# Four pads and a moved small buffer shift TensorE's moving operands by 256 bytes against its loaded ones

### What is the reference?

```python
q_rot, k_rot = (rotate(q), rotate(k))
scores = scale * np.matmul(q_rot, k_rot.transpose(0, 1, 3, 2))
scores = scores - np.max(scores, axis=-1, keepdims=True)
attn = np.exp(scores)
attn = attn / (np.sum(attn, axis=-1, keepdims=True) + 1e-09)
x = np.matmul(attn, v)              # then rearranged to 2304 tokens x 512
h = x @ w_in                        # 512 -> 2048
sp = np.where(h > 20.0, h, np.log1p(np.exp(np.minimum(h, 20.0))))
y = (h * np.tanh(sp)) @ w_out       # 2048 -> 512
```

### What was edited?

Only the places of buffers in SBUF change; no instruction is added, removed or put in another order. `sum_late` moves to the front, which shifts `win_hi`, `win_lo`, `wout_lo` and `id_f` by 160 bytes. Unused tensors are put in five places: ahead of `x_raw`, `xb_h`, `xb_l` (96 bytes); ahead of the attention's buffers and `wout_hi` (256 bytes); ahead of `v_st`; ahead of `gh` and `gl`; and ahead of `t_lo` (256 bytes each).

```diff
+        sum_late = both("sum_late", [P, 9, PAIRS - EARLY])
         win_hi = both("win_hi", [P, KC, DF], F32R)
...
         id_f = both("id_f", [P, P])
-        sum_late, rec_late = both("sum_late", [P, 9, PAIRS - EARLY]), both("rec_late", [P, 9, PAIRS - EARLY])
+        rec_late = both("rec_late", [P, 9, PAIRS - EARLY])
         rt = [both("rt_early", [9 * EARLY, P]), both("rt_late", [9 * (PAIRS - EARLY), P])]
 
 
+        both("below_x", [P, 24])
         early = ExitStack()
...
+        both("below_wide", [P, 64])
         one = ExitStack()
...
         pt = sb1("pt", [P, 2, NT, S])
+        sb1("below_v", [P, 64])
         v_st = sb1("v_st", [P, 2, NT, D])
...
         s_sb = sb2("s_sb", [P, 2, 3, HALF_T])
+        sb2("below_gates", [P, 64])
         with ExitStack() as early_h:
             h_first = early_h.enter_context(nc.sbuf_tensor("h_first", [P, CHUNKS * TB], F32))
         gh = sb2("gh", [P, 2, 7, HALF_T], F32R)
         gl = sb2("gl", [P, 2, 7, HALF_T], F32R)
+        sb2("below_tables", [P, 64])
         with ExitStack() as early_sums:
             t_raw = early_sums.enter_context(nc.sbuf_tensor("t_raw", [P, SEVEN, 3, HALF_M], F32))
         t_lo = sb2("t_lo", [P, SEVEN, 3, HALF_M], F32R)
```

### What does the profiler show before the change?

How to read it: one execution, slowest core, us unless ns; L and a number is a source line. 1 busy time by engine, 2 the same in 40 slices (tenths; PEclk the granted TensorE clock), 3 DMA queues, 4 the chain that set the end, 5 groups by cost and what they waited for, 6 DMA issues and landing times.

```text
span 609.4 us, 15370 instructions
## 1 busy us (share of the span) xinstructions
PE 602.1 (99%) x6066; PEld 528.6 (87%) x6066; DVE 466.2 (77%) x804; ACT 402.1 (66%) x632; POOL 247.7 (41%) x242
## 2 busy tenths in 40 slices
PE   8999999999999999999999999999999999999997
PEld 5666666666666679999999999999999999999997
DVE  6878878878878888989758768678587686686785
ACT  5977878877878889756564654736547555646451
POOL 3998888998998456201302203105004022022000
PEclk9999999999999999999999999999999999999999
DMA  7587767767765740102102102111021021020000
GB/s 275 160 252 213 216 202 206 212 213 243 207 208 164 198 115 2 35 1 70 35 2 70 34 7 62 34 37 37 29 69 34 0 69 34 0 69 0 34 0 35
DMA packets 44960, 59.19 MB, mean 97 GB/s; under 512 B 4976, under 2 KB 32688, under 8 KB 44912
## 3 DMA queue, kind: packets, MB, share of 16 engines
q1 hardware_dynamic: 44912, 58.54, 32.5%
HBM read 42.60 MB, written 9.51 MB: 86 GB/s over the span
## 4 chain that ended last, share of the span: by engine, by line
PE 90%; DVE 4%; DMA 2%; ACT 2%; POOL 1%; issue 1%; ACTq 0%; SPq 0%; DVEq 0%; POOLq 0%
PE ps_s L801 14%; PE ps_s L727 12%; PE ps_h L881 10%; PE ps_h L882 10%; PE ps_h L883 10%; PE ps_y L895 9%; PE ps_y L894 9%; PE ps_y L896 9%; PE ps_t L769 7%; DMA start_t<-start_in 1%; PE ps_t L787 1%; DMA wout_raw<-qk_in 1%; DVE m_sb L1271 1%; DVE gl L1329 1%; DVE m_sb L1283 1%
## 5 line engine op out<-in xcount | busy, mean ns | idle before, releaser
L881 PE MATMUL ps_h<-xb_h,win_hi 128*128 128x256 f32 x576 | 159.4, 277 | 0.0
L883 PE MATMUL ps_h<-xb_h,win_lo 128*128 128x256 f32 x576 | 159.2, 276 | 0.0
L882 PE MATMUL ps_h<-xb_l,win_hi 128*128 128x256 f32 x576 | 159.2, 276 | 0.0
L651 POOL TENSOR_TENSOR x_raw<-x_raw,y_sb 128x256 f32<-128x256 f32 x36 | 35.5, 1015 | 227.3 <-DMA y_sb<-r_early 130.4
L1078 ACT ACTIVATE m_sb<-m_sb 128x1024 f32<-128x1024 f32 x35 | 37.1, 1061 | 137.4 <-DVE m_sb L1271 137.1
L1181 DVE TENSOR_SCALAR_CACHE_REDUCE minus_s<-ps_s 128x576 f32<-128x576 f32 x144 | 106.0, 753 | 26.3 <-PE ps_s L727 23.9
L881 PEld LDWEIGHTS ps_h<-xb_h,win_hi 128*128 128x128 f32 x576 | 108.2, 188 | 0.5 <-issue 0.4
L882 PEld LDWEIGHTS ps_h<-xb_l,win_hi 128*128 128x128 f32 x576 | 108.1, 188 | 0.0
L883 PEld LDWEIGHTS ps_h<-xb_h,win_lo 128*128 128x128 f32 x576 | 108.1, 188 | 0.0
L894 PE MATMUL ps_y<-wout_hi,gh 128*128 128x256 f32 x360 | 101.2, 281 | 0.7 <-DVE gl L1329 0.4
L895 PE MATMUL ps_y<-wout_lo,gh 128*128 128x256 f32 x360 | 101.3, 281 | 0.0
(11 more groups left out here) (107 smaller groups left out, 1270.5 us busy)
## 6 DMA issues: line engine op xcount, KB each, us to landing
raw_b<-qk_in SPq DMA_DIRECT2D x15, 576.0 KB, 4.5
start_t<-qk_in SPq DMA_DIRECT2D x14, 576.0 KB, 4.3
v_st<-v_in SPq DMA_DIRECT2D x32, 160.0 KB, 2.8
x_transposed<-xt SPq DMA_DIRECT2D x64, 72.0 KB, 2.5
x_raw<-x_transposed SPq DMA_DIRECT2D x9, 512.0 KB, 3.8
y_out<-y_sb SPq DMA_DIRECT2D x18, 256.0 KB, 2.1
qk_b<-qk_a SPq DMA_DIRECT2D x29, 144.0 KB, 2.4
win_raw<-w_in SPq DMA_DIRECT2D x16, 256.0 KB, 4.4
```

Source lines behind the costliest of these rows:

```text
L881: nc.tensor.matmul(o, wh, xb_h[:, k, :], start=(k == 0), stop=False)
L882: nc.tensor.matmul(o, wh, xb_l[:, k, :], start=False, stop=False)
L883: mm = nc.tensor.matmul(o, wl, xb_h[:, k, :], start=False, stop=(k == KC - 1))
```

### What were the times without the change?

| | |
|---|---|
| Time, median of 3 runs | 610.93 us (610.77 to 611.54) |
| Profiled execution, its own time | 611.58 us |
| Its span | 609.4 us |
| Busy: PE, PEld | 602.1 us (99%), 528.6 us (87%) |
| Busy: DVE, ACT, POOL | 466.2 us, 402.1 us, 247.7 us |
| Granted TensorE clock | 1.0 of full speed |
| Chain that ended last, PE's share | 90% |
| of it: L881 to L883 (`hidden`) | 10% each |
| of it: L894 to L896 (`project`) | 9% each |
| of it: L801 (V), L727 (scores), L769 (transposes) | 14%, 12%, 7% |

### What happened to the run time?

New time over old: 1.0218, so slower.

The changed kernel takes 624.46 us (median of 4 runs, 624.11 to 624.88), the kernel before 611.17 us beside it (610.77 to 611.54): a ratio of 1.0218, interval 1.0200 to 1.0236. It is slower by 13.3 us, where 20 us less was forecast. The title ahead counts four pads and a shift by 256 bytes. The edit has five pads, and what it does is to set every distance in the MLP to 256: the input product goes there from 320, the output projection from 0 and 192.

A forecast was written before the change was run, and what follows sets the result against it. TensorE was taken to bound the MLP without a gap; 18 us from the MLP and 2 us from the attention, all on the chain that ends last, summed to 20 us less: likeliest 591 us, range 578 to 604.

The forecast's parts named there:

- TensorE bounds the MLP without a gap: MLP: 866 matmuls start in 100 us, one every 115.5 ns, at the full granted clock.
- addresses make the difference between 113 and 118 ns, by two reads of TensorE that meet: MLP: two read streams meet in the same part of SBUF, dear at distance 0; hidden 113.3 ns, projection about 117.9.
- 256 is the middle, and so at least as good as 320: MLP pairs, all put at 256: cheaper near the middle; if merely as good as 320, 7 us gained.
- the 7 to 29 us that the MLP was to give back: MLP: 7 us if 256 only equals 320, 29 us if the whole loss goes; about two thirds taken, 18 us.
- the projection would gain 4.6 to 11.2 ns per matmul: Output projection, 1,566 matmuls: 4.6 ns each gives 7 us; removing the whole loss of 11.2 ns gives 17.5 us.
- the prediction's 117.9 ns per projection matmul: Output projection before the change: cost per matmul inferred from 115.5 ns overall and 113.3 ns in the hidden product.
- the products could fall to 106.7 ns: Both MLP products: 256 columns at 2.4 GHz; removing the whole loss gains 17.5 and 11.4 us, 29 us in all.
- the attention gives 2 us: Attention: 32 V products, 2.57 us against 2.40, give back at most 5 us; with waits and transposes counted, 2 us.
- The strongest way to the other side: MLP: projection dear for non-address reasons, hidden loses 4.6 ns on 1,728 matmuls, 8 us more, 619 us; slower overall 0.05.

### Why was the prediction wrong?

The main cause of the 13.3 us: TensorE pays for the distance between the start of what moves and the start of what it loads for the next matmul, and a distance of 256 bytes costs exactly as much as a distance of 0. The change put every MLP pair at 256. The input product, which stood at 320 and took 113.3 ns per matmul from its second block on, went to 120.0 ns, the dearest spacing measured. Of the 12.5 us that the MLP grew, 10.3 came from that product and 2.2 from the output projection.

What shows it: with one pad that put every distance in the MLP at 0 the kernel took 624.46 us, the same as the changed one at 256. That pad moved the tokens and all that lies behind them but not the input weights, and the hidden product went from 113.3 to 120.0 ns. With the changed kernel shifted as a whole by 96 bytes, so that the distances stayed and every start in the MLP fell on a multiple of 128 bytes, it took 624.11 us. With the kernel before shifted as a whole by 32 bytes it took 611.06 us against 611.01. So shifting the starts did nothing, and a distance did.

Point by point:

- **That TensorE bounds the MLP without a gap: right.** 833 matmuls started in 100 us of the changed kernel, and the whole 12.5 us went into the span.
- **That addresses make the difference between 113 and 118 ns, by two reads of TensorE that meet: right as far as the distance goes.** Eight layouts of the same instructions, the kernel before and the changed one among them, had mean spacings in the hidden product from 113.3 to 120.0 ns. That two reads meet in the same part of SBUF is the likely reading of it; it was only argued.
- **That 256 is the middle, and so at least as good as 320: wrong, and this is the step that failed.** Distances of 0, 192 and 320 were visible, and they were laid on a circle of 512 bytes on which 256 is the farthest point from 0. A circle of 256 bytes fits the three as well, and on it 256 is 0. No row showed the period. Measured, 256 costs 120.0 ns like 0, so the 7 to 29 us that the MLP was to give back became 12.5 us more.
- **That the projection would gain 4.6 to 11.2 ns per matmul: wrong.** It lost 2.2 us in all. Where a third of its matmuls moved `wout_lo` at a distance of 192, it had 117.8 ns on average before, against 120.0 in the stretches that moved the tables of weight sums, and it lost that. What there was to win was also read a little low: the prediction's 117.9 ns per projection matmul came from a count that takes in matmuls begun before the window, and the starts give 118.4.
- **That the products could fall to 106.7 ns: not seen.** None of the distances tried brought a stage under 113.3 ns. With 128 and 384 bytes, the farthest from 0 and 256, the kernel took 619.93 us at 118.6 ns per matmul.
- **That the attention gives 2 us: wrong, it gave nothing.** V product and end of the attention stood at 2.57 us and 221.5 us in both traces, though V's distances all changed by 256. If the rule of the MLP holds for it, that is no change at all; it wasn't tried with another shift. The start of what the transposes move went from 448 to 256 past that of what they load, which the MLP's rule would make dearer, and the mean from start to start stayed at 29.8 ns: the rule was not seen in them.
- **The strongest way to the other side had half of it.** It had the hidden product lose 4.6 ns for 8 us and put the time at 619 us. The loss was 6.7 ns. It left the projection as it was because of causes other than addresses, where in fact most of its matmuls had only moved from one dear distance, 0, to another, 256.

The Trainium skill, in "TensorE: Matmul & The Clock Gate", section "Step-by-step: what each phase is for", says that TensorE has two independent read ports for SBUF and that loading the next weights takes no read bandwidth from the running matmul. By it no pad would change anything. These runs differ from it: one pad of 192 bytes alone took the kernel from 611.01 to 624.46 us. The measurement decides.

Open is the law behind the distances. 0 and 256 are alike, 128 and 384 are alike, and 64, 320 and 448 reach 113.3 ns, all of which fits a period of 256 bytes. But none of these three holds it all the time: 64 and 448 alternate with about 117.8 ns, and 320 has 117.8 ns in the first block. In the output projection a mix of 448, 320 and 64 took 117.7 ns. Not tried was a layout with 320 in the hidden product and 64 throughout the projection, which would join the cheapest stages of two kernels.

### What carries over to other kernels?

When matmuls like these follow each other with a load under each (256 columns of fp32r moving, 128 loading), the byte distance between moving and loaded operands was worth up to 6% of their time, and pads of 64 to 256 bytes were enough to change it; but a padding rule needs its period measured, and two or three distances in one trace don't give it. Before a layout is laid on a guess, take one stage and run it at 0, 64, 128 and 256 bytes, and read the start-to-start spacing over several blocks instead of the total, since one distance can show two levels. A stage that already sits at a cheap distance is the larger risk of a pad that moves everything.

### What did the runs show of the hardware?

Spacing from start to start of an fp32r matmul that moves 256 columns and loads 128, at the full granted clock, by distance:

| distance, modulo 512 | spacing, ns | seen in |
|---|---|---|
| 0 | 120.0 | both products of the layout with all the MLP's distances 0; the tables before |
| 256 | 120.0 | both products of the changed kernel, and shifted by 96 bytes |
| 128 and 384 | 118.6 | the hidden product and the projection of one kernel |
| 32 | 117.2 on average | one hidden product |
| 448 and 320, some at 64 | 117.7 on average | the projection of the same kernel |
| 64 and 448 | 113.3 and about 117.8, by stretches | projection and hidden product of one kernel |
| 320 | 113.3, and 117.8 in most or all of the first block | the hidden product before, and shifted by 32 bytes |

At 2.4 GHz the steps are whole cycles: 256 cycles, one per column, are 106.7 ns, 113.3 is 16 cycles more and 120.0 is 32 more. At 128 bytes the single spacings repeated over five matmuls (115, 118, 122, 120, 119 ns, with a ns or two to and fro), though their operands and addresses repeat over other numbers. That, and the two levels at 64, 320 and 448, suggest that the price depends also on how far the load has already come when the matmul starts, so that a pattern keeps itself going. In the layout shifted by 32 bytes the level at 320 rose from 113.3 to 117.8 ns across two small transposes between two runs of matmuls, with the same distance and the same kind of instruction. No run isolates the cause.
